# Attention in front of two feed-forward layers: weighing by blocks of keys, the k loads behind the sums, cumulative rows from GpSimd

## The diff under test

Weighing goes over blocks of keys: `weigh(t)` multiplies block t of the values with a run of all later queries, into an output region `OUTS` that starts 128 columns before the second half of PD. All copies of the pair must be done before `weigh(0)`. The first tile of queries has a matmul of its own, since 576 columns don't fit one. `probT` is laid out by head and block of keys, and other tiles lie in the parts that it leaves unused. SyncE issues k behind `load_r`; the rows of cumulative sums are issued by GpSimd, directly after it added up the sums of a pair. The order on TensorE becomes `weigh(0)`, `weigh(1)` before `score(3)`, `weigh(2)` before `score(4)`, and `weigh(3)`, `weigh(4)` at the end.

```diff
+LATER = S - P
+        OUTS = PD[:, 512 - P:512 - P + S]
 # copy_turned
+            src = PC[:, 512 * (unit % 2):512 * (unit % 2 + 1)]
+            cols = slice(P * (j - 1), P * (j - 1) + ROWS[j])
+            if j == 0:
+                dst, src = probT[pp][:, :, 2, 0:P], src[:, 0:2 * P].rearrange("p (x n) -> p x n", n=P)
+            elif j == 1:
+                dst, src = probT[pp][:, :, 0:2, cols], src.rearrange("p (x t n) -> p x t n", x=2, n=P)
+            elif j < TAIL:
+                dst, src = probT[pp][:, x, 0:j + 1, cols], src[:, 0:P * (j + 1)].rearrange("p (t n) -> p t n", n=P)
             else:
+                t0, t1 = ((0, SPLIT), (SPLIT, QT))[x]
+                dst = probT[pp][:, :, t0:t1, cols].rearrange("p x t n -> p t x n")
+                src = src[:, 0:P * (t1 - t0)].rearrange("p (t x n) -> p t x n", x=2, n=ROWS[j])
+            copy(dst, src).then_inc(done, 1)
 # SyncE
             def loads(p, pp):
-                load_cums(p + 1, 1 - pp)
                 store_r(p - 1)
-                load_qk(p + 3, 1 - pp)
+                load_q(p + 3, 1 - pp)
                 load_r(p - 1)
+                load(sp, kd, kin, p + 3, 1 - pp, q_loaded)
                 load_v(p + 1, 1 - pp)
 # GpSimd
+            def load_cums(p, pp):
+                at_least(pool, masked, TILES * (p - 1))
+                for x in range(2):
+                    row = cum_d[2 * p + x:2 * p + x + 1, :]
+                    pool.dma_start(cum_rows[pp][x][:, :], row[:, 0:P * TAIL].to_broadcast([P, P * TAIL])
+                                   ).then_inc(cum_loaded[pp], 16)
+                    pool.dma_start(cum_tail[pp][64 * x:64 * x + 64, :], row.to_broadcast([64, S])
+                                   ).then_inc(cum_loaded[pp], 16)
             for p in range(PAIRS):
                 r_added(p, p % 2)
                 if p + 2 < PAIRS:
-                    mask_tail(p + 2, p % 2)
+                    load_cums(p + 2, p % 2)
                 if EARLY_FROM <= p < EARLY_FROM + 8:
                     split_early(2 * (p - EARLY_FROM))
                     split_early(2 * (p - EARLY_FROM) + 1)
                 if p + 2 < PAIRS:
+                    mask_tail(p + 2, p % 2)
                     tails(p + 2, p % 2)
 # VectorE, out_scaled
-                                            PD[:, 0:S], RT_last if last else RT[:, :], ALU.mult
+                                            OUTS, RT_last if last else RT[:, :], ALU.mult
 # TensorE
-                def weigh(j):
+                def weigh(t):
...
-                    if j == 0:
+                    if t == 0:
                         pe.wait_ge(v_loaded[side], 24 * (pair - side) + 48)
                         at_least(pe, out_copied, pair + 1)
-                    rows = ROWS[j]
-                    for unit in ((0,), (1,), (2, 3), (4, 5), (6, 7))[j]:
-                        pe.wait_ge(*copied(pair, unit))
-                    for t in range(j + 1):
-                        for hh in range(2):
...
-                            last = pe.matmul(PD[64 * hh:64 * hh + 64, P * j:P * j + rows], vin[side][:, t, hh, :], src,
-                                             start=(t == 0), stop=(t == j), skip_group_check=True)
+                        pe.sem_inc(pe_passed, 1)
+                        for unit in (ACT_COPIES[-1], DVE_COPIES[-1]):
+                            pe.wait_ge(*copied(pair, unit))
+                    first = max(P * (t - 1), 0)
+                    for hh in range(2):
+                        if t == 0:
+                            pe.matmul(PD[64 * hh:64 * hh + 64, 512 - P:512], vin[side][:, t, hh, :],
+                                      probT[side][:, hh, 2, 0:P], start=True, stop=True, skip_group_check=True)
+                    for hh in range(2):
+                        last = pe.matmul(PD[64 * hh:64 * hh + 64, 512 + first:512 + LATER], vin[side][:, t, hh, :],
+                                         probT[side][:, hh, t, first:LATER], start=(t == 0), stop=True,
+                                         skip_group_check=True)
...
                 turn_probs(0)
                 weigh(0)
                 weigh(1)
-                weigh(2)
                 score(3)
...
-                weigh(3)
+                weigh(2)
                 score(4)
                 turn_probs(2)
                 turn_probs(3)
+                weigh(3)
                 weigh(4)
```

More of the change, by code:

```diff
@@ L62 @@
 TAIL, SPLIT = QT - 1, 3
-TURNED_AT = [P * j * (j + 1) for j in range(QT)]
+LATER = S - P
 UNITS = [((0, 0), (0, 1)), ((1, 0), (1, 1)), ((2, 0),), ((2, 1),), ((3, 0),), ((3, 1),), ((TAIL, 0),), ((TAIL, 1),)]
@@ L159, in program @@
         KL = [a(f"KL{i}", [P, S], F32R) for i in range(2)]
-        QTH = [a(f"QTH{i}", [P, P], F32R) for i in range(2)]
-        QTL = [a(f"QTL{i}", [P, P], F32R) for i in range(2)]
         cum_rows = [[a(f"cum_rows{i}_{x}", [P, P * TAIL], F32) for x in range(2)] for i in range(2)]
-        prob = [[a(f"prob{x}_{j}", [P, KEYS[j]], F32) for j in range(TAIL)] for x in range(2)]
+        probT_at = a.at
+        probT = [a(f"probT{i}", [P, 2, QT, LATER], F32) for i in range(2)]
+        gap3 = [Places(nc, probT_at + 4 * LATER * (QT * n + 3)) for n in range(4)]
+        gap4 = [Places(nc, probT_at + 4 * LATER * (QT * n + 4)) for n in range(4)]
+        QTH = [gap3[2](f"QTH{i}", [P, P], F32R) for i in range(2)]
+        QTL = [gap3[3](f"QTL{i}", [P, P], F32R) for i in range(2)]
+        prob = [[gap4[2](f"prob{x}_0", [P, KEYS[0]], F32), gap3[x](f"prob{x}_1", [P, KEYS[1]], F32),
+                 gap4[x](f"prob{x}_2", [P, KEYS[2]], F32), a(f"prob{x}_3", [P, KEYS[3]], F32)] for x in range(2)]
+        r_rows = gap4[2]("r_rows", [P, P], F32)
+        pick = gap4[3]("pick", [P, 3, P], BF16)
+        over = gap4[3]("over", [P, 3, P], BF16)
+        for n in range(4):
+            assert gap3[n].at <= probT_at + 4 * (LATER * (QT * n + 3) + 2 * P)
+            assert gap4[n].at <= probT_at + 4 * (LATER * (QT * n + 4) + 3 * P)
         prob_tail = a("prob_tail", [P, KPAD], F32)
-        probT = [a(f"probT{i}", [P, TURNED_AT[TAIL] + KPAD], F32) for i in range(2)]
         scores = [a(f"scores{i}", [P, S], F32) for i in range(3)]
@@ L173, in program @@
         cum_tail = [a(f"cum_tail{i}", [P, S], F32) for i in range(2)]
-        pick = a("pick", [P, 3, P], BF16)
-        over = a("over", [P, 3, P], BF16)
         over_tail = a("over_tail", [P, 2, 64], F32)
@@ L183, in program @@
         nmax = a("nmax", [P, 2, TILES], F32)
-        r_rows = a("r_rows", [P, P], F32)
         assert a.at <= end, (a.at, end)
@@ L502, in copy_turned @@
             j, x = UNITS[unit][0]
-            if j < TAIL:
-                at, w = TURNED_AT[j] + P * (j + 1) * x, P * (j + 1) * len(UNITS[unit])
-            else:
-                at, w = TURNED_AT[j] + P * SPLIT * x, P * (SPLIT, QT - SPLIT)[x]
-            copy(probT[pp][:, at:at + w], PC[:, 512 * (unit % 2):512 * (unit % 2) + w]).then_inc(done, 1)
+            src = PC[:, 512 * (unit % 2):512 * (unit % 2 + 1)]
[6 more added lines that the diff above has]
+                dst, src = probT[pp][:, x, 0:j + 1, cols], src[:, 0:P * (j + 1)].rearrange("p (t n) -> p t n", n=P)
+            else:
+                t0, t1 = ((0, SPLIT), (SPLIT, QT))[x]
+                dst = probT[pp][:, :, t0:t1, cols].rearrange("p x t n -> p t x n")
+                src = src[:, 0:P * (t1 - t0)].rearrange("p (t x n) -> p t x n", x=2, n=ROWS[j])
+            copy(dst, src).then_inc(done, 1)
         def load(engine, dram, tile, r_, pp, loaded):
@@ L525, in _, with load_q @@
             sp.dma_start(s_in[:, :], s.rearrange("b h s -> (b h) s")).then_inc(s_loaded, 16)
-            def load_qk(r_, pp):
+            def load_q(r_, pp):
                 at_least(sp, k_turned, r_ - 1)
                 load(sp, qd, qin, r_, pp, q_loaded)
-                load(sp, kd, kin, r_, pp, q_loaded)
             def load_v(r_, pp):
@@ L536, in load_v @@
                 load(sp, vd, vin, r_, pp, v_loaded)
[L538 to L548, removed]
             load(sp, qd, qin, 0, 0, q_loaded)
@@ L553, in _ @@
             load(sp, qd, qin, 1, 1, q_loaded)
[L554 to L557, removed]
+            load_q(2, 0)
+            load(sp, kd, kin, 2, 0, q_loaded)
             sp.wait_ge(zeroed, 1)
@@ L593, in load_r @@
                              ).then_inc(r_loaded, 16)
-            load_qk(3, 1)
+            load_q(3, 1)
+            load(sp, kd, kin, 3, 1, q_loaded)
             load_v(1, 1)
             def loads(p, pp):
-                load_cums(p + 1, 1 - pp)
                 store_r(p - 1)
-                load_qk(p + 3, 1 - pp)
+                load_q(p + 3, 1 - pp)
                 load_r(p - 1)
+                load(sp, kd, kin, p + 3, 1 - pp, q_loaded)
                 load_v(p + 1, 1 - pp)
@@ L609, in _ @@
             loads(PAIRS - 4, 0)
-            load_cums(PAIRS - 2, 0)
             store_r(PAIRS - 4)
@@ L621, in _ @@
             load_v(PAIRS - 2, 0)
```

(21 more changed lines are left out.)

## What the kernel has to compute

```python
# q, k, v: (4, 8, 576, 64), s: (4, 8, 576), float32
scores = scale * np.matmul(q, k.transpose(0, 1, 3, 2))
causal = np.triu(np.ones((S, S), dtype=bool), k=1)
cum = np.cumsum(np.maximum(s, 0.0), axis=-1)
bias = -(cum[:, :, :, None] - cum[:, :, None, :])
scores = np.where(causal, -1000000000.0, scores + np.minimum(bias, 0.0))
attn = np.exp(scores - np.max(scores, axis=-1, keepdims=True))
attn = attn / (np.sum(attn, axis=-1, keepdims=True) + 1e-09)
x = np.matmul(attn, v)          # then the experts and the gated layer
```

## Where the time went without the edit

| | |
|---|---|
| time, median of 3 | 1290.39 us (1284.68 to 1291.48) |
| the profiled execution's time | 1285.43 us |
| its span | 1283.7 us |
| TensorE busy | 1231.6 us (96%) |
| VectorE, ScalarE, GpSimd busy | 519.0, 457.0, 354.2 us |
| mean granted TensorE clock | 0.989 |
| RT in the chain that ended last | 2% |

### Its profile

The page is one execution under the profiler, slowest core; times in us unless marked ns, Lnnn a source line. Parts: engine busy times, 40 slices in busy tenths (PEclk is TensorE's granted clock), DMA queues, the critical chain, the costliest instruction groups (busy, mean ns, idle before and its releaser), DMA issues.

```text
span 1283.7 us, 23574 instructions
## 1 busy us (share of the span) xinstructions
PE 1231.6 (96%) x7574; PEld 1059.0 (82%) x7575; DVE 519.0 (40%) x1056; ACT 457.0 (36%) x956; POOL 354.2 (28%) x448
## 2 busy tenths in 40 slices
PE   7888998899999999999999999899999999999998
PEld 6666776687888888888888888799999989999997
DVE  4455665556041516060506070544352634525211
ACT  4556666444433333334333343412222211221211
POOL 2112343215444445453445364410100101000000
PEclk8989999999999999999999999999999999999999
DMA  8855555345150665242424321410110101000000
GB/s 175 203 136 144 150 143 127 115 165 159 48 180 33 204 193 191 69 144 84 145 69 144 99 81 41 116 50 1 44 31 26 50 27 50 1 26 1 26 1 25
DMA packets 110213, 119.10 MB, mean 93 GB/s; under 512 B 71847, under 2 KB 71982, under 8 KB 110126
## 3 DMA queue, kind: packets, MB, share of 16 engines
q1 hardware_dynamic: 93646, 81.59, 22.1%
q0 software_dynamic: 6320, 20.71, 5.8%
q10 hardware_dynamic: 10192, 16.06, 3.5%
HBM read 97.44 MB, written 22.72 MB: 94 GB/s over the span
## 4 chain that ended last, share of the span: by engine, by line
PE 89%; DMA 3%; issue 3%; SPq 2%; ACT 1%; DVE 1%; POOL 0%; ACTq 0%; DVEq 0%; POOLq 0%
PE PB L1682 10%; PE PB L1681 10%; PE PB L1680 10%; PE PD L1680 9%; PE PD L1682 9%; PE PD L1681 9%; PE PA L1680 4%; PE PA L1682 4%; PE PA L1681 4%; PE PD L1549 4%; PE PB L1479 3%; PE PC L1715 3%; PE PC L1514 3%; DMA RT<-r_d 2%; PE PA L1688 1%
## 5 line engine op out<-in xcount | busy, mean ns | idle before, releaser
L1331 DVE CAST WX<-raw 128x1024 fp32r<-128x1024 f32 x56 | 58.4, 1043 | 269.6 <-DMA raw<-in_moe_w 269.6
L849 POOL TENSOR_TENSOR hsTl<-hsT,hsTh 128x512 fp32r<-128x512 f32 x84 | 124.7, 1505 | 108.5 <-ACT hsT L1038 108.5
L1680 PE MATMUL PB<-WX,xsTh 128*128 x344 | 137.5, 400 | 2.0 <-POOL xsTl L840 1.5
L1680 PE MATMUL PD<-WX,hsTh 128*128 x336 | 135.2, 402 | 0.0
L1682 PE MATMUL PB<-WX,xsTl 128*128 x344 | 134.8, 392 | 0.0
L1681 PE MATMUL PB<-WX,xsTh 128*128 x344 | 134.6, 391 | 0.0
L1682 PE MATMUL PD<-WX,hsTl 128*128 x336 | 131.6, 392 | 0.0
L1681 PE MATMUL PD<-WX,hsTh 128*128 x336 | 130.9, 390 | 0.0
L1386 DVE TENSOR_TENSOR gv<-sig,PB 128x384 f32<-128x384 f32 x72 | 39.9, 554 | 221.4 <-PE PB L1682 166.3
L1680 PE MATMUL PA<-x2h,WGh 128*128 128x384 f32 x284 | 96.3, 339 | 3.2 <-issue 3.2
L840 POOL TENSOR_TENSOR xsTl<-xsT,xsTh 128x512 fp32r<-128x512 f32 x42 | 60.2, 1434 | 134.0 <-ACT xsT L1021 134.0
(11 more groups left out here) (282 smaller groups left out, 2604.9 us busy)
## 6 DMA issues: line engine op xcount, KB each, us to landing
raw<-in_moe_w SPq DMA_DIRECT2D x28, 1024.0 KB, 5.2
y_d<-ys ACTq DMA_DIRECT2D x43, 256.0 KB, 2.6
cum_rows<-cum_d SPq DMA_DIRECT2D x32, 256.0 KB, 4.0
cum_tail<-cum_d SPq DMA_DIRECT2D x32, 144.0 KB, 4.3
out<-fin SPq DMA_DIRECT2D x18, 256.0 KB, 2.1
qin<-in_q SPq DMA_DIRECT2D x32, 128.0 KB, 2.3
vin<-in_v SPq DMA_DIRECT2D x32, 128.0 KB, 2.8
raw<-in_moe_w ACTq DMA_DIRECT2D x4, 1024.0 KB, 6.1
```

The lines of the kernel that those rows point to most:

```text
L849: nc.gpsimd.tensor_tensor(hsTl[:, cols], hsT[:, cols], hsTh[:, cols].bitcast(F32), ALU.subtract).then_inc(hTl_done, 1)
L1331: nc.vector.tensor_copy(high, source).then_inc(w_high, 1)
L1680: pe.matmul(acc, hi, w_hi, start=first, stop=False)
```

## Timing with the edit

Run time stayed within half a per cent, down by 0.39%.

| | before | after |
|---|---|---|
| time, median of 20 | 1289.22 us | 1283.78 us |
| lowest to highest | 1282.68 to 1292.88 | 1277.36 to 1287.32 |
| ratio to before | | 0.9961, 95% interval 0.9944 to 0.9978 |
| the profiled execution's span | 1283.7 us | 1280.0 us |

What follows compares the result with a forecast made beforehand. In attention, TensorE, otherwise nearly always busy, waits once per head pair for VectorE's scaling, which waits for late RT. 1.1 us per pair, 17 us over 15, plus some 6 us in early pairs: 1290.4 - 23 = 1267 us, range 1252 to 1283.

Steps and rivals of the forecast that it cites:

- RT waits behind the k loads: Attention, each pair of heads: RT issued about 1.8 us sooner behind no k loads, winning VectorE's 1.18 us idle before scaling.
- Fewer matmuls save 0.33 us per pair: Weighing on TensorE: same columns in 12 matmuls instead of 30, nine couples fewer at about 0.037 us each, saving 0.33 us.
- the 0.41 us: Weighing's start in each pair: it begins only when the last copy is done, 0.41 us behind the scaling, a loss.
- Issues moved to GpSimd are free: Attention's load issues: four more per pair leave SyncE; the forecast sum holds no cost for them.
- a risk for GpSimd's own time: GpSimd's row issues, with the wait for all copies, delay sums and TensorE 1.5 us per pair beyond gains; slower: 0.05.
- Early pairs give back 6 us: About three early attention pairs, with 4.05 us waits and lower clock: earlier RT returns 1 to 3 us more each.
- The sum was taken over 15 pairs: Whole attention stage: 1.1 us won per pair, counted over 15 pairs as 17 us.

## Afterwards

### Why the forecast had the direction right and the size wrong

The kernel became 0.4% faster (1289.22 to 1283.78 us, ratio 0.9961); forecast was 1267 us, a gain of 23. The main cause of the gain is the move of the k loads behind the load of the broadcast sums RT: alone it made the kernel 1.1% faster, 14 us (ratio 0.9891). The main cause of its being so small is that the two other parts gave most of it back: with both added to the k move the ratio is 0.9961, clear of 0.9891 by the intervals (0.9944 to 0.9978 and 0.985 to 0.9933). The new weighing lengthens the loop that RT closes: alone it made the kernel 1.0% slower, and added to the k move it brought the ratio from 0.9891 to 0.9929. The rows of cumulative sums issued by GpSimd delay the start and put broadcast loads in flight together with RT: alone they made the kernel 3.5% slower, and added to the k move they brought the ratio from 0.9891 to 0.9919. Each of these two steps from 0.9891 lies within the intervals, so how the loss divides between the two parts is not settled by the medians.

- **RT waits behind the k loads: right, but priced too high.** The forecast said that RT would be issued 1.8 us sooner and that VectorE's whole wait for it, 1.18 us a pair, could be won. With the k move alone, the time from one scaling to the issue of RT fell from 9.1 to 7.2 us, and eight steady pairs from 110.1 to 104.3 us, 0.7 us each. VectorE's wait for RT from 90 to 205 us fell from 12.6 to 0.5 us; its wait for the row sums that GpSimd added up late rose from 2.1 to 5.9 us and took part of it.
- **Fewer matmuls save 0.33 us per pair: wrong in size, and wrong in place.** The four pieces of weighing take 3.15 us in the chain instead of 3.28: 0.13 us. And the forecast summed a pair's weighing, though its parts count differently. The first part, between the scaling and the turned sums, grew from 768 to 1024 columns per head, and it starts only after the last copy (0.41 us). The forecast charged the 0.41 us and not the longer first part. That stretch went from 3.4 to 4.2 us at the full clock, and it delays the store of the sums and with it the next RT. With the new weighing as the only change eight steady pairs took 122.2 us instead of 110.1. With its second block moved behind the turned sums they took 110.2 us and the whole was as fast as before (ratio 1.0001): in the steady pairs those columns in that place were the cost. The three early pairs took 59.7 us even so, against 53.2, and that is not explained.
- **The clock made it dearer.** With the new weighing alone, TensorE waited 1.87 us ahead of a weighing whose 448-column matmuls then took 3.00 us; at the full clock the same ones took 1.70 us. Scaling to turned sums was 5.8 us in such a pair, and the pair took 16.0 to 16.4 us instead of 13.9 to 14.4. From 100 to 200 us TensorE's waits ahead of these weighings were 1.9 to 2.6 us; in the kernel before they were 1.0 to 1.5 us, at a granted clock of 1.00. A longer wait alone doesn't tell the clock behind it, though: after 1.85 and 2.19 us the weighing ran at the full clock, after 1.87 and 2.25 us at least partly at half. The Trainium skill, page "TensorE: Matmul & The Clock Gate", section "What's actually happening", says that the throttled clock is the array's default state and activity releases it; the traces agree, with a granted clock of 0.93 over 100 to 200 us in this kernel, where TensorE was busy 85.09 us, and 1.00 in the one whose second block comes later, where it was busy 90.41.
- **Issues moved to GpSimd are free: wrong.** They were reckoned only as work taken from SyncE, and as a risk for GpSimd's own time. What they did was in the DMA queues. The first rows landed 4 us later (18.4 instead of 14.4 us), and the first scaling began 5.3 us later; with this part as the only change they landed 2.6 us later and the first scaling began 6.1 us later. With the k move in both kernels and RT issued at the same 212.9 us, the scaling began at 216.4 us with the rows behind RT and at 220.0 us with the rows from GpSimd just ahead of it and between its DMAs. The Trainium skill, page "DMA: Bandwidth & Descriptors", section "Issuing engines are not separate DMA queues", states that DMAs of all issuing engines run on the same 16 DMA engines and interleave. By that rule RT shares them with four broadcast loads whoever issues them, and the 3.6 us agree.
- **The same parts are good or bad by what surrounds them.** With k behind RT, RT goes out ahead of GpSimd's row sums in the steady pairs (175.39 to 176.79 us, the rows from 177.47) and is 2.5 to 2.9 us on its way. Without the k move it goes out together with them, its DMAs take up to 5.5 us, and a steady pair takes 16.6 to 18.6 us. With k moved, GpSimd's part even helped: it splits weights while the rows are on their way, and eight steady pairs with the new weighing took 100.9 us instead of 108.6. Whether the early issue or the changed order of GpSimd's own work does it was not tried.
- **Early pairs give back 6 us: wrong.** Three of them won 1.1 us together. RT was issued sooner after the scaling there (9.5 instead of 11.0 us in the first), but it was longer on its way: the slowest of its three DMAs took 7.8, 7.8 and 6.1 us in the first three pairs, against 5.0, 5.5 and 5.6 before. A 1024 KB load of weights was issued by ScalarE at 42.9 us, in the midst of RT's issues, where before it went out 1.7 us ahead of them, and the rows and k were issued at 44.3 us and after. With the k move alone, without GpSimd's loads, the slowest took 6.4, 7.2 and 7.5 us, so GpSimd's loads are not needed for most of it: RT issued earlier meets the weight load and has k directly behind it. Which share is the weight load's, and which that of k, was not tried.
- **The sum was taken over 15 pairs** at the price of a steady one. Only eight were steady; 9.2 us were won in them, and the start, the noise loads and the end took 10.8 us in the profiled execution. That a steady pair won 1.15 us, where 1.1 was forecast, is in part luck. The forecast put it together from 1.18 us of waiting won, 0.41 us lost to the last copy and 0.33 us of fewer matmuls. Measured were 0.7 us for the k move alone, 1.0 us with GpSimd's issues added, for which the forecast had nothing, and 1.15 us with the new weighing too, 0.1 us more.

What stays open: the two profiled executions end attention at nearly the same time (253.1 and 253.6 us), while the medians differ by 5 us. In the profiles the difference lies in the last layer, where the kernel before had one wait of TensorE of 3.19 us, of which the profile names no cause. Of the seven changed kernels only one had a like wait (2.13 us). The same holds for the k move alone: 8.6 of its 14 us show in attention. Whether that wait belongs to the kernel before or comes and goes is not known from one profile of each.

### What to carry to other kernels

Where one transfer closes a loop (store, load, scale, multiply, store), draw the loop with its times first, and price each part of a change by whether it lies on it: here 1.8 us of issues taken off it in each pair made the kernel 14 us faster (8.6 us of it in attention in the profile), and columns put onto it cost 12 us, though their sum over a pair did not grow. Before issues move to another engine, look at what else will be in flight when the load that the loop waits for goes out. And price the start, the end and disturbed rounds by themselves, not as steady rounds.

### What was not expected of the hardware

Broadcast rows issued by GpSimd took a median of 5.5 us (256 KB) and 6.6 us (144 KB) from issue to landing over the whole kernel, against 4.0 and 4.3 us when SyncE issued them. The Trainium skill, page "DMA: Bandwidth & Descriptors", section "Latency and other measured facts", gives a first-byte latency of about 1 us on GpSimd's path and about 0.6 us on SyncE's. The 1.5 to 2.3 us measured here are more than that difference; the GpSimd loads also went out at another moment, and the runs don't part the two.
